# Where VectorE's split rests and three small TensorE products stand in an attention and two-layer kernel

**Profiler page.** The page is one execution under the profiler, slowest core; times in us unless marked ns, Lnnn a source line. Parts: engine busy times, 40 slices in busy tenths (PEclk is TensorE's granted clock), DMA queues, the critical chain, the costliest instruction groups (busy, mean ns, idle before and its releaser), DMA issues.

```text
span 486.1 us, 8638 instructions
## 1 busy us (share of the span) xinstructions
PE 467.6 (96%) x3022; PEld 408.4 (84%) x3022; DVE 375.3 (77%) x1171; ACT 188.1 (39%) x382; POOL 140.9 (29%) x213
## 2 busy tenths in 40 slices
PE   8999999999999999999999999999999999999991
PEld 5777788888899799779989988998997899888871
DVE  6877777689888998999689779968975986982450
ACT  4667778623142211433223133322304642651340
POOL 5777787420310400141131112113103212320110
PEclk9999999999999999999999999999999999999997
DMA  9988872110550630091450045044109005500001
GB/s 273 319 255 267 273 241 78 33 34 0 195 186 1 221 160 1 9 358 58 173 194 36 11 177 212 24 167 172 63 1 374 27 23 179 201 23 0 1 22 43
DMA packets 30041, 61.76 MB, mean 127 GB/s; under 512 B 6576, under 2 KB 19760, under 8 KB 25904
## 3 DMA queue, kind: packets, MB, share of 16 engines
q0 software_dynamic: 6592, 39.85, 22.3%
q1 hardware_dynamic: 22544, 20.53, 13.4%
q10 hardware_dynamic: 864, 0.84, 0.6%
HBM read 54.93 MB, written 6.29 MB: 126 GB/s over the span
## 4 chain that ended last, share of the span: by engine, by line
PE 86%; DVE 7%; issue 2%; ACT 2%; DMA 1%; POOL 0%; DVEq 0%; POOLq 0%
PE psum L1272 13%; PE psum L1289 10%; PE psum L1451 6%; PE psum L1426 5%; PE psum L1053 5%; PE psum L1427 5%; PE psum L1395 4%; PE psum L1433 4%; PE psum L1062 4%; PE psum L1396 4%; PE psum L1405 4%; PE psum L1091 4%; PE psum L1298 3%; PE psum L1088 2%; PE psum L1221 2%
## 5 line engine op out<-in xcount | busy, mean ns | idle before, releaser
L1289 PE MATMUL psum<-xs,w_sb 128*128 128x192 f32 x384 | 65.8, 329 | 0.0
L1726 DVE TENSOR_SCALAR_CACHE_REDUCE key_wide<-keys,thr 128x1536 bf16<-128x1536 f32 x35 | 63.3, 1808 | 0.6
L1272 PE MATMUL psum<-shared,w_sb 128*128 128x192 f32 x384 | 63.5, 326 | 0.2 <-ACT shared L876 0.2
L1272 PEld LDWEIGHTS psum<-shared,w_sb 128*128 128x128 f32 x384 | 62.5, 190 | 1.3 <-issue 1.0
L1289 PEld LDWEIGHTS psum<-xs,w_sb 128*128 128x128 f32 x384 | 62.2, 190 | 0.0
L742 POOL DMA_INDIRECT w_sb<-w,widx x32 | 33.2, 1038 | 99.6 <-DVE widx L1819 65.5
L766 POOL TENSOR_TENSOR gain<-spread,cst 128x1 f32<-128x1 f32 x12 | 8.6, 715 | 149.6 <-DVE spread L1921 149.0
L1426 PE MATMUL psum<-wout_hi,turned_hi 128*128 128x512 f32 x96 | 38.6, 402 | 1.2 <-ACT turned_hi L876 1.2
L1395 PE MATMUL psum<-win_hi,yT_hi 128*128 128x512 f32 x96 | 38.4, 400 | 0.4 <-ACT yT_hi L906 0.4
L829 ACT ACTIVATE keys<-keys,nmax 128x184 f32<-128x184 f32 x96 | 37.3, 438 | 3.2 <-DVE nmax L1554 3.2
L1427 PE MATMUL psum<-wout_lo,turned_hi 128*128 128x512 f32 x96 | 37.6, 391 | 0.0
(11 more groups left out here) (213 smaller groups left out, 992.4 us busy)
## 6 DMA issues: line engine op xcount, KB each, us to landing
shared<-vT SPq DMA_DIRECT2D x8, 384.0 KB, 6.4
shared<-v_main SPq DMA_DIRECT2D x8, 384.0 KB, 3.8
x_rows<-xs SPq DMA_DIRECT2D x8, 384.0 KB, 5.1
shared<-kT SPq DMA_DIRECT2D x7, 384.0 KB, 6.7
shared<-qT SPq DMA_DIRECT2D x7, 384.0 KB, 6.4
w_sb<-w_in SPq DMA_DIRECT2D x4, 512.0 KB, 6.2
w_sb<-w_out SPq DMA_DIRECT2D x8, 256.0 KB, 5.4
w_sb<-v_tail SPq DMA_DIRECT2D x16, 48.0 KB, 3.8
```

The costliest lines, as they stand in the source:

```text
L1272: mm = pe.matmul(turn[u % 2][:, i * CAP:(i + 1) * CAP], w1_sb[:, par, first:first + P], xT[:, c, :], start=(c == 0), stop=(c == KC - 1))
L1289: mm = pe.matmul(turn[u % 2][:, (d % 2) * CAP:(d % 2 + 1) * CAP], w2_sb[:, par, first:first + P], hT[:, c, :], start=(c == 0), stop=(c == ...
L1726: link(dve.tensor_scalar(hits, keys[:, :], cand, -float(CAP), ALU.is_ge, ALU.add, accum_out=count[:, :]))
```

**Timings so far.**

| | before |
|---|---|
| median of 3 runs | 488.89 us (487.74 to 527.86) |
| profiled execution, time and span | 487.88 us, 486.1 us |
| TensorE products busy | 467.6 us (96%), 3022 of them |
| TensorE weight loads busy | 408.4 us (84%) |
| VectorE busy | 375.3 us (77%) |
| ScalarE busy | 188.1 us (39%) |
| GpSimd busy | 140.9 us (29%) |
| chain that ended last | TensorE 86%, VectorE 7%, issue 2%, ScalarE 2%, DMA 1% |
| mean granted TensorE clock | 0.994 |

**Reference program.**

```python
def reference(q, k, v, moe_w_gate, moe_w1, moe_w2, moe2_w_in, moe2_w_out, moe2_g_ln):
    # q, k, v: 2 x 8 heads x 768 x 64. Local window of 16 and 24 block summaries (max of k, mean of v)
    a = softmax(concat(where(|i-j| < 16, q k^T / 8, -1e9), q k_sum^T / 8 + log(32)))
    x = (a @ concat(v, v_sum)).transpose(0, 2, 1, 3).reshape(1536, 512)
    # 8 experts, each takes 192 tokens, the highest logits first
    logits = x @ moe_w_gate
    for idx in argsort(-logits.flatten()):          # assigned[tok] = e, while counts[e] < 192
        ...
    for e in range(8):                              # w1: 512 x 1024, w2: 1024 x 512
        out[assigned == e] = relu(x[assigned == e] @ w1[e]) @ w2[e]
    # dense layer: w_in 512 x 1024, w_out 1024 x 512
    h = out @ w_in
    solu = h * softmax(h)
    return ((solu - mean(solu)) / sqrt(var(solu) + 1e-6) * g_ln) @ w_out
```

**Change tried.** It moves work within the engines' orders, and cuts the rests of w2 in halves:

- VectorE's rests of w2 are made by chunks of 512 columns, eight for each expert, where there were four pieces of 1024 columns. For expert 6 six chunks stand ahead of the first sum, as before, and the last two after the sums of units 3 and 5; for expert 7 four stand ahead and the others after the sums of units 1, 3, 5 and 7. TensorE waits for each chunk.
- ScalarE's rounding of w2 for expert 7 starts one piece earlier: one after the exponential of the tile before, two after the tokens, one at unit 1.
- The rank products of expert 6 come after the second chunk of product 3 of expert 5, instead of ahead of that product. Those of expert 7 come after the first hidden unit of expert 6, instead of before a tile of the dense layer.
- The row numbers of expert 7 come within product 1 of expert 6, after its fifth chunk, instead of behind it, and VectorE reads them one sum earlier.
- The row numbers of expert 1 come ahead of the third turn of keys for expert 2.

```diff
@@ ScalarE
-                    if r == SPLIT[0] and f == 1:
+                    if r in SPLIT and f == 1:
                         round_w2(r, range(3, 4))
-                    if r == SPLIT[1] and f in (1, 3):
-                        round_w2(r, range((f + 3) // 2, (f + 5) // 2))
...
                         hidden_exp(n)
+                        if r + 1 == SPLIT[1]:
+                            round_w2(r + 1, range(1))
...
                         if r + 1 == SPLIT[1]:
-                            round_w2(r + 1, range(2))
+                            round_w2(r + 1, range(1, 3))
@@ TensorE
-            def product(r, d):
+            def product(r, d, amid=None):
...
+                    if amid is not None and c == 1:
+                        amid(r + 1)
...
             def product_split(r, d):
...
                     if d == 0:
                         pe.wait_ge(h_lo_ready, FC * k + c + 1)
-                        if c % 2 == 0:
-                            pe.wait_ge(w2_lo_ready, PIECES * k + c // 2 + 1)
+                        pe.wait_ge(w2_lo_ready, FC * k + c + 1)
...
+                    if r == SPLIT[0] and d == 1 and c == FC // 2:
+                        row_numbers(r + 1)
...
             def split_expert(r):
                 for f in range(FC):
                     hidden_split(r, f)
+                    if r == SPLIT[0] and f == 0:
+                        member_ranks(r + 1)
                 for d in range(KC):
                     product_split(r, d)
-                    if r == SPLIT[0] and d == 1:
-                        row_numbers(r + 1)
...
-                if r % 2 or r == 0:
+                if r == 0 or r % 2 and r + 1 != SPLIT[0]:
                     ranks_of(r + 1)
-                product(r, 3)
+                product(r, 3, ranks_of if r + 1 == SPLIT[0] else None)
...
                     if n == half == 0:
+                        row_numbers(1)
                         turn_keys(2, range(2, KEY_UNITS))
-                        row_numbers(1)
...
-                if r + 1 == E - 2:
-                    member_ranks(E - 1)
@@ VectorE
-            def rest_of_w2(r, pieces):
-                for j in pieces:
-                    dve.wait_ge(w2_hi_ready, PIECES * SPLIT.index(r) + j + 1)
-                    dve.tensor_tensor(w2_split[:, r % 2, piece(j)], w2_sb[:, r % 2, piece(j)],
-                                      w2_split[:, 1 - r % 2, piece(j)].bitcast(F32), ALU.subtract).then_inc(w2_lo_ready, 1)
+            def rest_of_w2(r, chunks):
+                for c in chunks:
+                    dve.wait_ge(w2_hi_ready, PIECES * SPLIT.index(r) + c * PIECES // FC + 1)
+                    cols = slice(c * DM, (c + 1) * DM)
+                    dve.tensor_tensor(w2_split[:, r % 2, cols], w2_sb[:, r % 2, cols],
+                                      w2_split[:, 1 - r % 2, cols].bitcast(F32), ALU.subtract).then_inc(w2_lo_ready, 1)
...
-            rest_of_w2(SPLIT[0], range(2))
+            rest_of_w2(SPLIT[0], range(4))
...
-            rest_of_w2(SPLIT[0], range(2, 3))
+            rest_of_w2(SPLIT[0], range(4, 6))
...
-                    if r == SPLIT[1] and f == 2:
-                        rest_of_w2(r, range(2, 3))
-                    if f == 4:
-                        rest_of_w2(r, range(3, 4))
+                    if r == SPLIT[0] and f in (3, 5):
+                        rest_of_w2(r, range((f + 9) // 2, (f + 11) // 2))
+                    if r == SPLIT[1] and f % 2:
+                        rest_of_w2(r, range((f + 7) // 2, (f + 9) // 2))
...
-                    if r == SPLIT[0] and d == 2:
+                    if r == SPLIT[0] and d == 1:
                         token_rows(r + 1)
...
-                        rest_of_w2(r + 1, range(2))
+                        rest_of_w2(r + 1, range(4))
```

**Estimate beforehand.** TensorE was taken to bound the kernel, busy 467.6 of 486.1 us, so only waits on VectorE could go. 0.6 + 1.7 - 0.3 = 2.0 us less, from about 488.4, gave 486.4 us, between 484.9 and 488.4.

**Outcome.** Run time stayed within half a per cent, down by 0.39%.

The kernel after takes 486.47 us in the median (485.30 to 487.40, 14 runs), the kernel before 488.41 us (14 runs measured with it). The ratio is 0.9961, with a 95% interval of 0.9951 to 0.9970: 1.9 us less. One of the 14 runs of before, 527.86 us, counts as slow and is not in the ratio.

The account below looks back on a forecast made before the run.

Parts of the forecast that it names:

- The rests by chunks: In the split stages, weight loads wait four times, 2.3 us in all, for VectorE's sums; halves save 1.7 us.
- the last chunk: It now stands ahead of the last rest of h and may cost 0.1 us.
- The rank products: Last experts' rank products wait 0.42 and 0.70 us; moving them gains 0.6 us, each limited to about 0.3.
- Expert 7's row numbers: They come half a product earlier, about 404.9, before their flags are done at 405.55; 0.3 us loss stays.
- Expert 1's row numbers: The gather starts some 0.5 us earlier, but the third key turn and next search come later by as much: 0.
- The feared way to slower: Later key turn delays stage one's search, which sets its end, and the chunk stops TensorE in both stages: 489.4 us.

**Why the prediction was right, and what it had wrong inside.**

The main cause of the gain is that VectorE's rests of w2 (the low parts of the split weights) no longer hold up its sums of TensorE's products in the last two experts. In one piece of 1024 columns such a rest took 1.23 us ahead of a sum for which TensorE waited; a chunk of 512 takes 0.69 us and fits between two sums. With the rests and ScalarE's rounding order put back as they were, and all else as in the new kernel, the hidden units of expert 6 took 9.97 us instead of 9.45 and those of expert 7 took 10.87 instead of 9.35. The kernel took 487.53 us, no measurable difference from the kernel before (ratio 0.9994, 0.9984 to 1.0004; the new kernel's is 0.9961, 1.6 us lower).

The forecast was 486.4 us, 2.0 below a base of 488.4. Measured were 486.47 us and 1.9 below (ratio 0.9961, 0.9951 to 0.9970). Its terms, one by one, by the traces of one execution of each kernel:

- The rests by chunks, forecast 1.7 us, measured 1.7, given that the weights are there in time. The parts are others than forecast: 0.5 us among the hidden units of expert 6 and 1.5 among those of expert 7, less 0.1 for the last chunk, and less 0.26 ahead of expert 6. There four chunks take 2.49 us where two pieces took 2.35, in a row of VectorE's work that sets the start of expert 6 and has nothing to spare. The forecast left that cost out.
- The rank products, forecast 0.6 us for both, of which some 0.3 for each. The first brought 0.6 us alone (21.03 against 21.61 from expert 5's first product to the dense product behind it); two products of expert 5 now cover the time in which VectorE makes its input. The second gave the forecast 0.3 us up to expert 6's first split product as long as the rests stayed whole (26.44 against 26.75 us), not the 0.70 us that it had waited, as VectorE's unbroken row of work up to the rest of x (the low part of expert 6's tokens) then sets the start, which is what the forecast said. With the chunks that row is longer and some 0.1 us is left of it (26.57 to 26.70 us in four executions, 26.72 to 26.77 in four with the rank product in its old place). With 1.2 us of the row put behind the rest of x, the stretch fell to 26.07 us, where TensorE no longer waited for the rest of x. What the forecast left out is that the rank product isn't free where it went: with it alone back, the hidden units of expert 6 took 9.18 us instead of 9.45. So in the new kernel the second move is a loss of 0.1 to 0.2 us.
- Expert 7's row numbers, moved into a product of expert 6, forecast as a loss of 0.3 us. Where they stand the loss is 0.5 us, as TensorE waits for the one-hot flags. But the forecast took the earlier gather to be worth nothing, since the tokens were in time before. Behind the tokens GpSimd also gives out the gather of expert 7's w2, and the change puts ScalarE's first rounding of w2 ahead of its emptying of the tokens. With the row numbers alone back in their old place the weights came later, ScalarE stood 2.25 us for them instead of 0.77, and the two stretches up to expert 7's first output product took 14.11 and 9.86 us instead of 13.50 and 9.35. By these traces the move saves 1.1 us there for 0.5, so its sign was wrong, and the change needs it only because of its own other part: with the rounding also taken from ahead of the tokens the first stretch was 13.50 us again. The timed runs don't confirm the balance: with the row numbers alone back the kernel took 485.96 us (ratio 0.9949, 0.9935 to 0.9964), which is not slower than the new kernel.
- Expert 1's row numbers, forecast as nothing: none was found. The gather is started 0.4 us earlier and the search 0.5 us later, and the means from expert 0's first product to expert 2's, over four executions with the old order and nine with the new, are 82.99 and 82.96 us, where single executions spread by 1.2 us.

So the sum is 1.7 us from the chunks and 0.6 from the first rank product, nothing from the second (0.3 gained ahead of expert 6 and 0.3 lost in its hidden units), less 0.5 for the row numbers: 1.8, which is what the traces of before and after differ by from expert 5 on. That the forecast came so close owes something to luck: the first rank product brought 0.3 us more than was taken for it and the second 0.3 less, the row numbers' place cost 0.2 more, the chunks' cost ahead of expert 6 was left out and their gain behind it put too low, and the change opens a loss of 1.1 us and avoids it by another of its moves. The chunks with ScalarE's order, and all small products as before, gained only 0.8 us (ratio 0.9983, 0.9971 to 0.9994).

The feared way to slower, a later search that sets the end of stage one, did not come: the two products that need the search's result took 0.39 us instead of 0.28, and VectorE still stood 0.48 us for them (1.45 before).

With expert 7's row numbers two chunks later, where the flags are done, and the second rank product back, the kernel took 484.92 us (ratio 0.9947, 0.9928 to 0.9965). With three of expert 6's rests behind the rest of x as well, and the rank product within a dense product, it took 485.10 us beside a slower base (ratio 0.9930, 0.9914 to 0.9946). The second beats the change beyond the intervals; for the first it is the stretches from expert 6 on that show it, 0.7 us less.

**What to carry to other kernels.**

Where one engine's filler work stands ahead of results that another waits for, cut it to the size of the gap that it fills: where the engine has gaps, the small price of a cut (0.07 us back to back, 0.15 alone here) is paid in idle time and the wait goes away. Where its row of work has no gap and sets another engine's start, the price is paid in full; leaving the pieces whole there was not tried. A wait that a trace shows is worth its length only if nothing else sets the next start: look for the engine that has no gap up to that start, and move its work. When a gather is moved in time, look at what stands behind it in the same queue, and at who waits for that, under the order of the changed kernel and not of the old one.

**What the runs showed that was not expected.**

- The same gather lands at different times. GpSimd gave out the tokens of expert 1 at 164.39 us in one execution and at 164.43 in another, with the same code up to there; TensorE began to turn them at 169.42 after 1.14 us of waiting in the first, and at 168.15 without a wait in the second. That is most of the scatter in stage zero (32.42 to 33.71 us in the new order) and as large as the effects looked for, so only the stretches behind it can be compared within some tenths. Two later stretches feel it too: a late gather of expert 6's weights lengthened the one ahead of expert 6 by 0.3 us (26.38 against 26.07), and one of expert 7's w2 its hidden units by 0.3 us (9.63 against 9.33). GpSimd's and TensorE's timelines of the first (the new kernel with expert 7's rank products alone back ahead of the dense product):

```profile
164.39 0.95 POOL L757 DMA_INDIRECT shared<-x_rows,sidx  x1 [4.21 <-DVE sidx L1841]
```

```profile
169.42 1.02 PE L1257 MATMUL psum<-cst,shared 128*128 128x128 f32 x8 [1.14 <-issue]
```

- The two instructions that gather expert 7's w2 took 1.76 and 1.95 us on GpSimd where they followed the token gather at once (so in all four executions with its row numbers in the old place), and 0.96 and 0.95 where GpSimd had waited about a microsecond ahead of them. In expert 1's stage four gathers in a row took 0.94, 0.91, 0.95 and 0.94 us, so a row of four isn't enough to cause it. The cause was not tried and stays open; it is 1.8 of the 3.3 us by which the weights were given out later with the row numbers back.
- From the start of the span to expert 0's first product the executions took 137.18 to 138.66 us, though nothing was changed there. The profile of after lies at 138.11 and that of before at 137.41, so the spans, 1.5 us apart, show less of the gain than the timed runs, 1.9.
